# Attention and two expert layers in one kernel: GpSimd writes x's quarters at another time, and VectorE splits two weight chunks between the batches

### What does this kernel compute?

```python
def reference(**kwargs):
    attn_out = _attn_ref(q, k, v, proj)      # (2, 8, 768, 64): hash buckets mask the scores
    x = attn_out.transpose(0, 2, 1, 3).reshape(1536, 512)
    g = x @ moe_w_gate                       # 512 x 1536
    x = (g * sigmoid(g) * (x @ moe_w_val)) @ moe_w_out
    h = x @ moe2_w_in                        # 512 x 2048
    g = np.maximum(h, 0.0) + alpha * np.minimum(h, 0.0)
    return g @ moe2_w_out
```

### What does the change do?

The first batch's quarters are no longer written right behind the low part of the second chunk: GpSimd waits for the last bias (`bias_ok` at 96), writes two quarters, widens the last inverses, writes the third quarter, cuts x's last two halves, and writes the fourth. For the second batch GpSimd waits until the output tiles of the last block but one are done, and writes the four quarters in a row; the low parts of that batch's first two chunks, which it wrote around them, are written by VectorE, one behind its first eviction (tile 1) and one behind its last (tile 5).

```diff
@@ gpsimd
             first_weights_lo(1)
-            for n in range(4):
+
+            pool.wait_ge(bias_ok, TILES)
+            for n in range(2):
                 x_full_quarter(0, n)
             widen(PAIRS - 1)
+            x_full_quarter(0, 2)
             for hf in range(2):
                 x_cut(PAIRS - 1, hf)
+            x_full_quarter(0, 3)
@@ gpsimd, end of a batch
                 if b + 1 < B:
 
-                    cut_w(w_count(b + 1, 0), 0)
-                    for n in range(2):
-                        x_full_quarter(b + 1, n)
-                    cut_w(w_count(b + 1, 1), 1)
-                    for n in range(2, 4):
+                    pool.wait_ge(out_ok, (BLOCKS - 1) * (b + 1))
+                    for n in range(4):
                         x_full_quarter(b + 1, n)
@@ vector
+            def next_weights_low(b, c):
+
+
+                dve.wait_ge(whi_ok, w_count(b, c))
+                nc.vector.tensor_tensor(w_lo[:, c, :], w_raw[:, c, :], w_hi[:, c, :].bitcast(fp32),
+                                        ALU.subtract).then_inc(wlo_ok, 1)
+
@@ vector, end of a batch
                     nc.vector.tensor_copy(out_s[:, t, :], psum[:, t, :]).then_inc(out_dve, 1)
+                    if b + 1 < B and t == 1:
+                        next_weights_low(b + 1, 0)
+                if b + 1 < B:
+                    next_weights_low(b + 1, 1)
```

### Where does the old version spend its time?

How to read it: one execution, slowest core, us unless ns; L and a number is a source line. 1 busy time by engine, 2 the same in 40 slices (tenths; PEclk the granted TensorE clock), 3 DMA queues, 4 the chain that set the end, 5 groups by cost and what they waited for, 6 DMA issues and landing times.

```text
span 808.2 us, 12660 instructions
## 1 busy us (share of the span) xinstructions
PE 785.2 (97%) x4460; PEld 733.2 (91%) x4460; DVE 632.1 (78%) x1066; ACT 454.6 (56%) x888; POOL 380.9 (47%) x330
## 2 busy tenths in 40 slices
PE   6999999999998999999999999999999999999998
PEld 6899999999977999999988888899999999888886
DVE  5999999999998788831399888659786028998884
ACT  3788888888887567652353342246676225522331
POOL 3342352352317866763544443186785545434320
PEclk9999999999999999999999999999999999999999
DMA  7955655654501021321313113031212222131102
GB/s 168 215 121 116 141 114 115 141 115 93 122 5 53 1 79 57 94 60 59 113 38 104 53 53 105 27 131 52 79 53 70 74 92 79 53 100 57 53 27 78
DMA packets 98750, 67.87 MB, mean 84 GB/s; under 512 B 31640, under 2 KB 86936, under 8 KB 98688
## 3 DMA queue, kind: packets, MB, share of 16 engines
q1 hardware_dynamic: 97056, 66.67, 31.4%
q10 hardware_dynamic: 1568, 0.39, 0.2%
q0 software_dynamic: 64, 0.00, 0.0%
HBM read 45.10 MB, written 3.15 MB: 60 GB/s over the span
## 4 chain that ended last, share of the span: by engine, by line
PE 73%; DVE 14%; ACT 7%; issue 2%; POOL 2%; DMA 1%; DVEq 0%; POOLq 0%; ACTq 0%
PE psum L1854 17%; PE psum L1856 16%; PE psum L1855 16%; PE psum L1750 9%; PE psum L1832 6%; ACT prob L944 3%; PE psum L1811 3%; PE psum L1808 3%; ACT pt_hi L918 2%; DVE g_lo L1627 1%; DVE expg L1579 1%; DVE sf L1617 1%; DVE in_lo L1570 1%; DVE t_lo L1520 1%; DVE in_lo L1562 1%
## 5 line engine op out<-in xcount | busy, mean ns | idle before, releaser
L1279 DVE TENSOR_TENSOR pt_lo<-psum,pt_hi 128x384 fp32r<-128x384 f32 x192 | 97.2, 546 | 10.8 <-ACT pt_hi L918 9.6
L918 ACT ACTIVATE pt_hi<-psum 128x384 fp32r<-128x384 f32 x192 | 83.8, 489 | 33.6 <-PE psum L1750 30.8
L944 ACT ACTIVATE prob<-psum,rbias 128x768 f32<-128x768 f32 x96 | 95.9, 999 | 6.6 <-DVE rbias L1294 6.6
L1750 PE MATMUL psum<-ident,prob 128*128 128x128 f32 x576 | 82.8, 280 | 8.4 <-ACT prob L944 8.2
L1286 DVE TENSOR_REDUCE negmax<-psum 128x1 f32<-128x768 f32 x96 | 90.7, 945 | 0.2 <-PE psum L1811 0.2
L1750 PEld LDWEIGHTS psum<-ident,prob 128*128 128x128 f32 x576 | 64.1, 141 | 22.7 <-ACT prob L944 18.4
L848 POOL TENSOR_TENSOR w_lo<-w_out_raw,w_hi 128x512 fp32r<-128x512 f32 x32 | 46.7, 1483 | 66.2 <-ACT w_hi L1152 66.2
L1855 PE MATMUL psum<-w_lo,g_hi 128*128 128x512 f32 x192 | 76.0, 396 | 0.0
L1856 PE MATMUL psum<-w_hi,g_lo 128*128 128x512 f32 x192 | 75.7, 394 | 0.0
L1854 PE MATMUL psum<-w_hi,g_hi 128*128 128x512 f32 x192 | 75.5, 393 | 0.0
L837 POOL TENSOR_TENSOR w_lo<-w_raw,w_hi 128x1024 fp32r<-128x1024 f32 x18 | 43.5, 2419 | 61.8 <-ACT w_hi L969 61.8
(11 more groups left out here) (217 smaller groups left out, 2361.2 us busy)
## 6 DMA issues: line engine op xcount, KB each, us to landing
w_out_raw<-moe_w_out SPq DMA_DIRECT2D x32, 256.0 KB, 2.9
w_raw<-moe_w_in SPq DMA_DIRECT2D x32, 256.0 KB, 3.8
w_raw<-moe_w_gate SPq DMA_DIRECT2D x24, 256.0 KB, 3.2
w_raw<-moe_w_val SPq DMA_DIRECT2D x24, 256.0 KB, 3.3
w_raw<-moe_w_out SPq DMA_DIRECT2D x32, 192.0 KB, 2.7
ka<-tk_hi SPq DMA_DIRECT2D x30, 192.0 KB
raw_k<-k SPq DMA_DIRECT2D x16, 192.0 KB, 3.2
raw_v<-v SPq DMA_DIRECT2D x8, 384.0 KB, 3.4
```

The source lines that it names most:

```text
L918: nc.scalar.activation(pt_hi[:, at // GROUP % 2, 3 * hf:3 * hf + 3, t_cols(t)], u.rearrange("p (k n) -> p k n", k=3), ACT.Copy).then_inc(h ...
L944: nc.scalar.activation(prob[:, g % 2, :].rearrange("p (h n) -> p h n", h=2), psum[:, s0:s0 + 2, 0:HALF], ACT.Exp, bias=rbias[:, u, 0:1], s ...
L1279: nc.vector.tensor_tensor(pt_lo[part], u.rearrange("p (k n) -> p k n", k=3), pt_hi[part].bitcast(fp32), ALU.subtract).then_inc(lo_ok, 1)
L1750: ins = nc.tensor.transpose(u[:, n * P:n * P + P], tile, ident[:, :])
```

### What were the times without the change?

| | |
|---|---|
| time, median of 3 (lowest, highest) | 808.98 us (807.67, 811.75) |
| profiled execution: time, span | 810.02 us, 808.2 us |
| PE busy | 785.2 us, 97% of the span |
| PEld (weight load) busy | 733.2 us, 91% |
| DVE (VectorE) busy | 632.1 us, 78% |
| ACT (ScalarE) busy | 454.6 us, 56% |
| POOL (GpSimd) busy | 380.9 us, 47% |
| granted TensorE clock | 0.997 |
| share of the chain that ended last | PE 73%, DVE 14%, ACT 7%, issue 2%, POOL 2% |

### What happened to the run time?

Slower: a run takes 0.55% more time than it did.

The kernel became slower: 813.7 us against 809.25 us before (medians of 12 executions each), a ratio of 1.0055 with a 95% interval of 1.0041 to 1.0068. That is 4.5 us, and above the forecast range of 806.6 to 810.2 us. The profiled execution took 815.99 us with a span of 814.1 us, one of the slower ones of the twelve.

The account below looks back on a forecast made before the run. TensorE was taken to set the pace, hardly ever idle. 0.3 us kept after attention, about 0 between the batches and a 0.3 us margin for small waits were put at -0.5 us: 808.4 us, range 806.6 to 810.2.

Parts of the forecast that it names:

- The last bias no longer waits for the quarters, up to 1.06 us back: End of attention: with the quarters behind VectorE's last bias, that bias no longer takes 1.61 us; gives back up to 1.06 us.
- Most of it is lost again by the fourth quarter behind x's cuts; 0.3 us stays: After attention: weight sums start about 0.75 us later, delaying ScalarE's rounding and p1's copy; 0.3 us of the gain stays.
- Between the batches it comes to about 0, with the first split ending just in time beside the quarters: Between batches: VectorE's split takes 1.75 us, ending about 533.1 us; next eviction some 0.6 us late; together about 0.
- The wait of 0.62 us for the low sums goes, since the quarters, the sums of x and those of the weights come 3 to 4 us earlier: Second batch: quarters and sums of x and weights come 3 to 4 us earlier, removing TensorE's 0.62 us wait.
- The strongest way to the other side: Between batches: split runs slowly beside the quarters, holding TensorE 2 us, first gain lost whole: 810.5 us; slower given 0.04.
- The total of -0.5 us: Whole kernel: the change was put at -0.5 us, 808.4 us; within 0.5% given 0.9.
- small waits: Later on in the kernel: a margin of 0.3 us for small waits.

### Why was the prediction wrong?

The main cause: between the batches GpSimd's quarters start while VectorE still has the first batch's last activations to finish. VectorE's last three instructions on SBUF take about 2.1 us each in place of 0.56 us, TensorE stands 2.61 us for their result, and in the profile of the change its granted clock then falls to 1.2 GHz for a while (in most executions, to judge by their mean clocks: with this part alone 0.993 or 0.994 in four of six, where the kernel before had 0.995 to 1.0). With the change between the batches alone the kernel took 812.79 us against 809.47 us (ratio 1.0043, 1.0031 to 1.0054); with one wait more, so that the quarters start behind that work, 810.41 against 809.74 us (1.0007, 0.9998 to 1.0016). The splits stayed on VectorE in both.

1. **"The last bias no longer waits for the quarters, up to 1.06 us back"**: right, and a little more came. The bias went from 1.61 to 0.16 us and the sum of attention's last part came 1.25 us earlier.

2. **"Most of it is lost again by the fourth quarter behind x's cuts; 0.3 us stays"**: the mechanism was right, the size was off. The rounding of the second sums started 1.41 us later and the copy behind it held TensorE 0.84 us. But VectorE's differences of the quarters ran beside the moved fourth quarter: two of them took 4.00 us where they had taken 2.89 us, and most of VectorE's lead was gone. TensorE's wait for the low part of the first sums was 1.20 us (0.22 us before), a term that the sum did not have. With the attention part alone the kernel was 1.3 us slower (ratio 1.0016, 1.0007 to 1.0026); with the fourth quarter ahead of the cuts the ratio was 0.9998 (0.9989 to 1.0006), and the two waits shrank from 1.2 and 1.0 us to 0.4 and 0.2 us.

3. **"Between the batches it comes to about 0, with the first split ending just in time beside the quarters"**: wrong, and this is the step that failed. It asked only what VectorE's new instruction would meet, and not what old instructions the quarters would meet in their new place. The kernel before had GpSimd wait for ScalarE's rounding of the chunk, which comes behind the last activations; taking that away let GpSimd start at 527.35 us with three of VectorE's instructions to come. In the changed kernel the split never ran beside the quarters: it took 1.22 us, at 536.87 us, when they were over. Where an experiment did put it beside them it took 2.63 us, and not the 1.75 us that was taken from an instruction beside GpSimd's shorter sums; TensorE then waited 1.18 us.

4. **"The wait of 0.62 us for the low sums goes, since the quarters, the sums of x and those of the weights come 3 to 4 us earlier"**: it went, but one of its reasons failed. From the second batch's first matmul to its first product with a sum of x TensorE took 17.73 us in place of 18.51 us. The quarters and the sums of x came earlier (with the change between the batches alone the sums of x were done at 541.5 us against 544.4 us before); GpSimd's sums of the weights did not. They began at 540.55 us against 540.75 us before, after 8.28 us of waiting for a transfer into the buffer that VectorE's second split frees.

5. **The strongest way to the other side** was named as a split that runs slowly beside the quarters and holds TensorE 2 us, 810.5 us. The kind of loss was right and its size near (2.61 us), but it was put on the wrong instruction, and no term stood for the clock. With TensorE kept busy by ten extra matmuls during the wait the ratio fell from 1.0043 to 1.0019 (1.001 to 1.0028), though the real work started no earlier. So the lower clock made up some 1.9 (give or take 1.2) of the 3.5 us of this part, and the waiting some 1.5 us (a loss of 2.4 us up to the second batch, 0.8 us of it won back).

6. **The total of -0.5 us** does not follow from its own terms: 0.3 us gained at the end of attention, about 0 between the batches and 0.3 us kept for small waits make about 0. That slip of 0.5 us is small beside the miss of 4.5 against -0.5 us.

The parts add up: 1.3 us for the end of attention and 3.5 us for the part between the batches are 4.8 us, and the whole change measured 4.5 us.

The rows bear out what the Trainium skill says in "GPSIMD Engine Reference", section Specifications: GpSimd shares its SBUF interfaces with VectorE, with contention for VectorE's instructions that have two SBUF inputs. The instructions slowed here (the bias, the last activation, the low parts, the split) are all of that kind, while the move of an output tile out of PSUM took 0.68 or 0.69 us beside the quarters and without them. On the clock, the Trainium skill's "TensorE: Matmul & The Clock Gate", section What's actually happening, says that the chip sets it by how busy TensorE has been recently; the trace agrees, with the clock at 0.50 from 536 to 538 us, behind the wait of 2.61 us, and with no such fall where the wait was filled; but one profile had the same wait unfilled and no fall.

What stays open: why the clock fell in the attention stage of the one profile of the whole change (1.4 us there) and not in that of the attention part alone, with the same waits of 1.2 and 0.8 us. The executions of the attention part alone had mean clocks of 0.995 to 0.998, so it is no large part of their time. Nor is it known why the time from the second chunk's first product to the second batch was 0.39 us longer with the attention part alone.

### What carries over to other kernels?

When GpSimd's work moves earlier, list VectorE's instructions with two SBUF inputs in the stretch where it will land, the old ones first: each may take as long as a whole instruction of GpSimd, here 2.1 us for 0.56 us. Look at the transfers too: where the moved work frees a buffer no earlier, what is read into that buffer comes no earlier either. A semaphore wait that seems only to feed an instruction may also keep two engines apart; before taking it away, see what it ended behind. And where TensorE is hardly ever idle, a new wait of 2 to 3 us can cost more than its length, since the clock may fall behind it; here, where it fell, the fall added 1.55 us to a wait of 2.61 us.

### What did the runs show of the hardware?

- VectorE's instructions with two SBUF inputs went one for one with GpSimd's: three in a row took 2.08, 2.21 and 2.15 us beside quarters of 2.09 us each, though each takes 0.56 us by itself. A split of 1.22 us took 2.63 and 2.81 us beside them. The tiny bias of 128 x 2 took 1.61 us beside them and 0.16 us alone.
- GpSimd is slowed as well, but less: four quarters took 8.36 us beside that work and 7.20 us at the end of attention in the kernel before, where of that kind of work only the bias ran beside them.
- The same wait of 2.61 us was followed by a lower clock in one profile and not in another. In the six executions with the change between the batches alone the time went from 810.8 us, with the clock at 2.4 GHz behind the wait, to 814.2 us at a mean clock of 0.993.
